# The first chunk of one expert is started from the early tokens, while the last block of tokens is still being routed

**Profiler page.** How to read it: one execution, slowest core, us unless ns; L and a number is a source line. 1 busy time by engine, 2 the same in 40 slices (tenths; PEclk the granted TensorE clock), 3 DMA queues, 4 the chain that set the end, 5 groups by cost and what they waited for, 6 DMA issues and landing times. The chain is left out here.

```text
span 1043.1 us, 17997 instructions
## 1 busy us (share of the span) xinstructions
PE 923.6 (89%) x5324; PEld 682.5 (65%) x5325; DVE 715.1 (69%) x2169; ACT 571.4 (55%) x1226; POOL 660.6 (63%) x622
## 2 busy tenths in 40 slices
PE   4498779999999999999999999999950699989996
PEld 1144658667667667666767766765820689978995
DVE  4979999999999999999999899950215311141210
ACT  2567778777678767667877767762201222141221
POOL 7699988987788878788788779650152311221221
PEclk9999989999999999999999999999975699999998
DMA  6711212112112111221111221110002621101100
GB/s 196 226 43 54 58 35 70 54 49 65 54 53 64 55 59 54 58 59 54 54 59 55 56 61 39 34 35 10 11 21 89 210 108 47 50 31 50 50 20 30
DMA packets 59093, 64.69 MB, mean 62 GB/s; under 512 B 8192, under 2 KB 42112, under 8 KB 59008
## 3 DMA queue, kind: packets, MB, share of 16 engines
q1 hardware_dynamic: 55088, 54.21, 17.1%
q0 software_dynamic: 3920, 9.48, 2.8%
HBM read 54.85 MB, written 9.60 MB: 62 GB/s over the span
## 5 line engine op out<-in xcount | busy, mean ns | idle before, releaser
L570 POOL TENSOR_TENSOR scores<-scores,below 128x576 f32<-128x576 f32 x144 | 199.5, 1413 | 94.5 <-ACT below L641 94.5
L912 PE MATMUL m_ps<-xT,w_sb 128*128 128x192 f32 x1152 | 199.6, 329 | 0.0
L912 PEld LDWEIGHTS m_ps<-xT,w_sb 128*128 128x128 f32 x1152 | 187.8, 192 | 0.0
L787 DVE MAX8 top<-upper 128x8 f32<-128x288 f32 x384 | 156.3, 449 | 14.7 <-POOL lower L529 14.4
L789 DVE MATCH_REPLACE8 upper<-top,upper 128x288 f32<-128x288 f32 x288 | 126.1, 443 | 0.0
L869 PEld LDWEIGHTS t_ps<-ident,probs 128*128 128x128 f32 x720 | 80.9, 142 | 66.0 <-issue 61.5
L869 PE MATMUL t_ps<-ident,probs 128*128 128x128 f32 x720 | 108.7, 282 | 14.7 <-ACT probsT L678 12.2
L649 ACT ACTIVATE probs<-scores,shift 128x576 f32<-128x576 f32 x144 | 112.3, 788 | 12.3 <-issue 7.8
L857 PE MATMUL s_ps<-k_sb,q_sb 64*64 64x288 f32 (+1 forms) x576 | 101.1, 458 | 18.4 <-POOL ident L537 6.4
L678 ACT COPY probsT<-t_ps 128x640 f32<-128x640 f32 x192 | 103.0, 563 | 17.9 <-PE t_ps L869 16.1
L578 POOL TENSOR_SCALAR probs<-probs,inverse 128x576 f32<-128x576 f32 x144 | 105.2, 751 | 7.5 <-DVE inverse L770 7.5
(11 more groups left out here) (161 smaller groups left out, 1755.8 us busy)
## 6 DMA issues: line engine op xcount, KB each, us to landing
k_sb<-keys_t SPq DMA_DIRECT2D x48, 288.0 KB, 2.9
v_sb<-values SPq DMA_DIRECT2D x48, 256.0 KB, 2.6
raw<-e_w SPq DMA_DIRECT2D x8, 1024.0 KB, 8.8
q_sb<-queries_t SPq DMA_DIRECT2D x48, 96.0 KB, 1.9
maxout_rows<-x_rows SPq DMA_DIRECT2D x18, 256.0 KB, 2.0
w_sb<-w SPq DMA_DIRECT2D x2, 1536.0 KB, 11.1
v_sb<-values SPq DMA_DIRECT2D x48, 32.0 KB, 2.6
stage<-w_t SPq DMA_DIRECT2D x1, 1536.0 KB, 8.8
```

The lines of the kernel that those rows point to most:

```text
L570: nc.gpsimd.tensor_tensor(scores[:, r % RING, i, :], scores[:, r % RING, i, :], below[:, i, :], ALU.subtract).then_inc(masked_ready, 1)
L787: nc.vector.max(best, src).then_inc(topk_step, 1)
L912: ins = nc.tensor.matmul(dst[:, a * BLK:(a + 1) * BLK], w_sb[:, w, c, (first + a) * P:(first + a + 1) * P], xT[:, m % 2, c, b % SPAN * BLK ...
```

**Starting point.**

| what | value |
|---|---|
| median of 3 runs (lowest, highest) | 1044.73 us (1041.93, 1044.95) |
| the profiled execution's own time, its span | 1044.69 us, 1043.1 us |
| mean granted clock of TensorE over the span | 0.966 |
| TensorE matmul busy | 923.6 us (89%) |
| VectorE, ScalarE, GpSimd busy | 715.1, 571.4, 660.6 us |
| TensorE busy in 780 to 800 us, in 800 to 820 us | 1.33 us, 3.32 us |
| granted clock of TensorE in 780 to 820 us | 0.50 |
| granted clock of TensorE in 700 to 760 us | 1.00 |

**Task.**

```python
def reference(q, k, v, w1, w2, w3, w_out, modality_id, w_gate, modality_bias, e_w1, e_w2):
    scores = q @ k.T / sqrt(64)                     # q, k, v: 4 x 8 x 576 x 64
    scores = where(scores >= kth_largest(scores, 32), scores, -1e9)
    x = softmax(scores) @ v                         # as 2304 rows of 512
    x = maximum(maximum(x @ w1, x @ w2), x @ w3) @ w_out        # 512 -> 768 -> 512
    logits = x @ w_gate + modality_bias[modality_id]            # 8 experts
    e = argmax(logits, axis=1); p = softmax(logits)[e]
    out = zeros((2304, 512))
    for i in range(8):
        mask = e == i                               # the rows of expert i
        out[mask] = p[mask] * (maximum(x[mask] @ e_w1[i], 0) @ e_w2[i])   # 512 -> 1024 -> 512
    return out
```

**Change tried.** The two blocks become one. The buffers of the attention are declared in an inner stack, and the experts' buffers lie in the places that it frees; the PSUM banks of the experts are those of the attention. The routing is done in two parts, of 15 and of 3 tiles. After the early part VectorE also picks the expert with the most early tokens (`pick_first`), and its first chunk of 384 early tokens is fetched, turned and worked through before the tables are known. Its weights are loaded in round 50. The late part is chosen, counted and placed in the course of this first chunk, and the loops over experts and chunks begin after it. The groups of the last rounds are put in another order. VectorE adds the ways of the last three units instead of GpSimd. At the start two weight loads are issued two rounds later. After its last expert, SyncE loads one expert more, which is not used. The diff, cut to its core (the bodies that only moved are left out):

```diff
-NCH = TOKENS // CH + E - 1
+NCH = TOKENS // CH + E
+FIRST_TURNS = ((), (0, 1), (2,))
+COUNT_LATE_AT = 2
+RUN_LATE_AT = 1
...
-LAST_PARTS = PARTS[:2] + [
-    [(1, ("T", 1)), (0, A[3]), (1, ("L", 1)), (0, A[4]), (0, A[5])],
-    [(1, ("Y", 2)), (1, ("X", 2)), (0, ("Y", 0)), (1, ("T", 2)), (0, ("X", 0)), (1, ("L", 2))],
-    [(0, ("T", 0)), (0, A[6]), (0, ("L", 0))] + [(0, g) for g in A[7:]],
+LAST_PARTS = PARTS[:1] + [
+    [(1, ("X", 1)), (1, ("Y", 2)), (0, A[2])],
+    [(1, ("X", 2)), (1, ("T", 1)), (0, A[3]), (1, ("L", 1))],
+    [(1, ("T", 2)), (0, A[4]), (1, ("L", 2)), (0, A[5])],
+    [(0, A[6]), (0, A[7])],
+    [(0, ("Y", 0)), (0, ("X", 0)), (0, A[8]), (0, ("T", 0)), (0, A[9]), (0, ("L", 0)), (0, A[10]), (0, A[11])],
     [(0, ("Y", 1)), (0, ("Y", 2)), (0, ("X", 1)), (0, ("X", 2))],
     [(0, ("T", 1)), (0, ("L", 1)), (0, ("T", 2)), (0, ("L", 2))]]
...
-CHOOSE_AT, COUNT_AT = ROUNDS, ROUNDS + 2
+COUNT_AT = LAST_START + RPB
+RECTIFY_LAST, TURN_LAST = COUNT_AT + 2, COUNT_AT + 3
+TURN_AT = {("T", 1): (0,), ("T", 2): (1,), ("L", 2): (2,)}
...
+def pick_first(nc, sh, part, link, ready):
+    star = sh.star[:, :]
+    link(nc.vector.tensor_copy(sh.seen[:, :], part.running[:, :, part.n - 1]))
+    link(nc.vector.tensor_reduce(sh.most[:, :], sh.seen[:, :], AX.X, ALU.max))
...
+    nc.vector.tensor_copy(sh.star_i[:, :], sh.star_f[:, :]).then_inc(ready, 1)
...
+        x_ps = [t_ps[:, 0:512], t_ps[:, 512:1024]]
+        h_ps = [s_ps[:, 0, :], s_ps[:, 1, :], o_ps[:, :]]
+        y_ps, count_ps = m_ps[0:2], m_ps[2]
...
         @block.sync
+                if r == 0:
+                    load_weights(wo_sb[:, :, :], w_out, w3o_in_sem)
+                elif r == 1:
+                    load_weights(w3_sb, w_in[WAYS], w3_in_sem)
+                    load_weights(wg_sb[:, :, :], w_gate, w3_in_sem)
+                elif r == COUNT_AT:
+                    sp.wait_ge(pv_done, ROUNDS)
+                    sp.wait_ge(star_ready, 1)
+                    load_expert(sp.value_load(shared.star_i[0:1, 0:1], min_val=0, max_val=E - 1))
...
             with sp.Fori(0, n_used) as a:
+                wait_apart(sp, passed2, low_ready, a * PIECES + PIECES)
+                load_expert(sp.value_load(act_i[0:1, 0, bass.ds(a + 1, 1)], min_val=0, max_val=E - 1))
...
         @block.gpsimd
+            write_list(nc, pool, shared, early, list_dram, range(EARLY))
...
+            pool.wait_ge(star_ready, 1)
+            for i in range(XT):
+                pool.wait_ge(x2_stored[i], 16 * (SUPERS - 1))
+            fetch(0, pool.value_load(shared.star_i[0:1, 1:2], min_val=0, max_val=E * CAP - CAP), EARLY)
+            second = pool.value_load(shared.star_i[0:1, 2:3], min_val=CH, max_val=E * CAP - CAP + CH)
+            keep_info(0)
+            write_list(nc, pool, shared, late, list_dram, range(EARLY, T))
+            pool.wait_ge(x_turned, SUBS)
+            for i in range(XT):
+                pool.wait_ge(x2_stored[i], 16 * SUPERS)
+            fetch(1, second)
+            store_rows(0)
+            pool.wait_ge(tables_ready, 1)
...
         @block.scalar
+                if r == RECTIFY_LAST:
+                    for n in range(PIECES):
+                        at.append(0.0)
+                        steps.append(lambda n=n: high_piece(0, n))
...
+            for f in range(FB2):
+                h_high_part(0, f)
+                if f == RUN_LATE_AT:
+                    gate_exp(nc, act, shared, late_part, late)
+            for n in range(SUBS):
+                out_rows(0, n)
+                for m in FIRST_TURNS[n]:
+                    x_high_part(1, m)
...
         @block.vector
+            choose_experts(nc, shared, early_part, early, link)
+            running_counts(nc, dve, early_part, early, link, s_ps[:, 0, :])
+            work_out_places(nc, dve, shared, early_part, early, link, s_ps[:, 0, :], shared.region)
+            pick_first(nc, shared, early_part, link, star_ready)
+            for m, u in LAST_UNITS:
...
+                nc.vector.tensor_tensor(hT[:, m % 2, first:first + 2, half * BLK:(half + 1) * BLK], both[0], both[1],
+                                        ALU.add).then_inc(ways_added, 1)
...
+            for n in range(PIECES):
+                if n == PIECES - 1:
+                    wait_apart(dve, passed, moe_ready, PLACE[SUPERS - 1, ("X", 1)] + 1)
+                low_piece(0, n)
+            x_low_part(0, range(SUBS))
+            link = linker(dve, late.step)
+            wait_apart(dve, passed, moe_copied, len(ORDER))
+            choose_experts(nc, shared, late_part, late, link)
+            for f in range(FB2):
+                h_low_part(0, f)
+                if f == RUN_LATE_AT:
+                    running_counts(nc, dve, late_part, late, link, count_ps)
+                    work_out_places(nc, dve, shared, late_part, late, link, count_ps, shared.base)
...
+            nc.vector.tensor_copy(rows_i[:, :], rows_f[:, :]).then_inc(tables_ready, 1)
+            for n in range(SUBS):
+                x_low_part(1, FIRST_TURNS[n])
...
         @block.tensor
+            for item in round_items(TURN_LAST):
+                moe_group(*item[1:])
+                for n in TURN_AT[item[2]] if item[2] in TURN_AT else ():
+                    turn_x(0, n)
+            pe.wait_ge(early.places_ready, 1)
+            wait_apart(pe, passed2, low_ready, PIECES // 2)
+            pe.wait_ge(x_low, SUBS)
+            for f in range(FB2):
+                hidden_products(0, f)
+                if f == COUNT_LATE_AT:
+                    wait_apart(pe, passed, moe_copied, len(ORDER))
+                    count_tokens(nc, pe, shared, late_part, late, count_ps)
+            wait_apart(pe, passed2, low_ready, PIECES)
+            for n in range(SUBS):
+                out_products(0, n)
+                for m in FIRST_TURNS[n]:
+                    turn_x(1, m)
             pe.wait_ge(tables_ready, 1)
             n_used = pe.value_load(totals_i[0:1, 0:1], min_val=1, max_val=E)
-            for n in range(SUBS):
-                turn_x(0, n)
```

More of the change, by code:

```diff
@@ L195, in __init__ @@
         self.one_hot = sb("one_hot", [P, T, E])
-        self.count = sb("count", [P, E, T])
-        self.running = sb("running", [P, E, T])
-        self.place = sb("place", [P, E, T])
         self.pos = sb("pos", [P, T])
         self.pos_u = sb("pos_u", [P, T], U32)
+        self.region = sb("region", [P, E])
+        self.index = sb("index", [P, E])
+        self.seen = sb("seen", [P, E])
+        self.most = sb("most", [P, 1])
+        self.star = sb("star", [P, E])
+        self.other = sb("other", [P, E])
+        self.skip = sb("skip", [P, E])
+        self.base = sb("base", [P, E])
+        self.star_f = sb("star_f", [1, 3])
+        self.star_i = sb("star_i", [1, 3], I32)
         self.row_start = sb("row_start", [1, E, NJ])
         self.chunk_id = sb("chunk_id", [1, NC1, E])
-        self.rank_id = sb("rank_id", [1, E, E])
+        self.rank_id = sb("rank_id", [1, E + 1, E])
+class Part:
+    def __init__(self, nc, ctx, run, lo, hi):
+        sb = lambda name: ctx.enter_context(nc.sbuf_tensor(f"{name}_{run}", [P, E, hi - lo], F32))
+        self.lo, self.hi, self.n = lo, hi, hi - lo
+        self.keep, self.count, self.running, self.place = sb("keep"), sb("count"), sb("running"), sb("place")
 class RouteSems:
@@ L264, in count_tokens @@
+def count_tokens(nc, pe, sh, part, sems, count_ps):
     pe.wait_ge(sems.one_hot_ready, 1)
-    hot = sh.one_hot[:, :, :].rearrange("p t e -> p (t e)")
-    nc.tensor.matmul(count_ps[:, 0:T * E], sh.later[:, :], hot, start=True, stop=True)
-    nc.tensor.matmul(count_ps[:, T * E:2 * T * E], sh.ones[:, :], hot, start=True, stop=True)\
+    hot = sh.one_hot[:, part.lo:part.hi, :].rearrange("p t e -> p (t e)")
+    n = part.n * E
+    nc.tensor.matmul(count_ps[:, 0:n], sh.later[:, :], hot, start=True, stop=True)
+    nc.tensor.matmul(count_ps[:, n:2 * n], sh.ones[:, :], hot, start=True, stop=True)\
@@ L313, in write_list, with program @@
     pool.wait_ge(sems.list_written, 16 * len(tiles))
-def attention_and_maxout(nc, qT, kT, v, w_in, w3T, w_out, w_gate, modality, bias, shared, x2_dram, list_dram):
+def program(nc, qT, kT, v, w_in, w3T, w_out, w_gate, modality, bias, e_w1, e_w2, shared, x2_dram, list_dram, out):
     with ExitStack() as ctx:
+        sem = lambda name: ctx.enter_context(nc.semaphore(name))
         sb = lambda name, shape, dt=F32: ctx.enter_context(nc.sbuf_tensor(name, shape, dt))
[L320 to L345, removed]
@@ new lines, in program @@
+        ident, logits, mod64 = shared.ident, shared.logits, shared.mod64
+        early_part, late_part = Part(nc, ctx, "early", 0, EARLY), Part(nc, ctx, "late", EARLY, T)
+        more = sb("more", [1, E, NJ])
+        amount = sb("amount", [1, E])
+        rem = sb("rem", [1, E])
+        used = sb("used", [1, E])
+        used_other = sb("used_other", [1, E])
+        rem_star = sb("rem_star", [1, E])
+        rem_other = sb("rem_other", [1, E])
```

(234 more changed lines are left out.)

457 lines of the change are left out of this document (140 added, 317 removed).

**After the run.** Run time went down by 4.2%.

The changed kernel takes 1000.13 us (median of 4 runs, 998.47 to 1002.66), the kernel before 1044.84 us in the same comparison. The ratio is 0.958, with a 95% interval of 0.955 to 0.961. The profiled execution took 1000.0 us at a span of 998.4 us, 44.7 us less than the span before.

What follows compares the result with a forecast made beforehand. TensorE was taken to bound both sides of a 46.9 us wait. A 42 us gain at the first product, less 3 us and 2 to 3 us of stalls, gave about 37 us: 1007 us, between 999 and 1018 us.

Steps and rivals of the forecast that it cites:

- a gain of 42 us at the first product: Between TensorE's last gate logits and the experts' first product: the 46.9 us wait shrinks to about 5 us.
- 5 to 6 us of new waits: Stalls set against the gain: 3 us of TensorE's time for late counting, 2 to 3 us for chunk 1's turns.
- The count 20 us earlier: End of the attention: reordered groups bring the early count some 20 us sooner, at about 728 us.
- The moved weight loads at the start: Kernel start: issuing these loads later could give or cost a few us.
- the late w3: Slower case: w3, two rounds later, delays GpSimd's weight differences and attention; near 1050 us, chance of slower 0.03.
- The first product at 778 us, set by the fetch: Start of the experts: list writes end near 754 us, fetching follows, first product about 5 us after the last logits.
- 24 us of fetching: Between the early list writes and the first product: 24 us, taken from 32 us before, partly shared with weight loads.
- The late counting between two of VectorE's parts of the hidden rows (`hTl`): First chunk: late counting in VectorE's queue costs 3 us of TensorE's time.
- The turns that end directly ahead of the second chunk: Before chunk 1's first product: its turns end directly ahead of it and cost 2 to 3 us.
- The lower clock of the first chunk: First chunk: 37.1 us against 34.8 us of the next under a lower clock; this 2.3 us was left in.

**Why the prediction was right.**

The forecast was 1007 us between 999 and 1018 us, from a gain of 42 us at the first product less 5 to 6 us of new waits. Measured were 1000.1 us, at the fast end. The mechanism was right: most of TensorE's wait between the last maxout groups and the experts went away, and its work stayed the same. The sum was some 7 us too low.

**The main cause.** Before, TensorE stood nearly idle for 46.9 us between its last gate logits (773.3 us) and the first product of an expert (820.2 us), while VectorE routed and GpSimd wrote the list, read it and gathered, one behind the other, with SyncE's weight loads from 795.9 us on beside the last of it. In the changed kernel these are 1.9 us (770.9 to 772.8 us): everything that the first chunk needs is made ready under the last maxout groups, and all that it does not need is done under the chunk itself. Three parts of this were undone singly. With the late routing and the tables ahead of the first chunk the kernel took 1014.8 us; with the weights loaded only after the last logits 1014.3 us; with the early count 20 us later 1020.1 us. These branches ran side by side, so their prices (15, 14 and 20 us) are not to be added: each shows how far its branch pushes the first product back (to 787.0, 784.9 and 790.8 us, from 772.8 us). The later count takes the weights' load with it, but there the fetch ended last, by 7.6 us. Two parts of the change were not run by themselves: the joining of the two blocks (before, nothing of the second block ran until 778.4 us, 5.1 us behind the last logits) and the sums that moved from GpSimd to VectorE.

**The count 20 us earlier: right in mechanism, low in size.** It came 27.2 us earlier (721.3 against 748.5 us). About 20.5 us are the reordered groups, as forecast: with their order put back the count came at 741.8 us. The other 6.7 us are the weight loads moved at the start: alone in the kernel before they brought the count 6.75 us forward.

**The moved weight loads at the start, forecast as a few us either way: a gain.** Put alone into the kernel before, they took 5.7 us off (1037.5 against 1043.2 us). The keys had waited 7.7 us behind 3 MB of weights that were needed later. The forecast had feared the opposite, that the late w3 would hold up the attention; that did not happen.

**"The first product at 778 us, set by the fetch": the step that failed.** The forecast let the 15 list writes end near 754 us, put 24 us of fetching behind them, and took the fetch for what ends last. The writes ended at 745.3 us, since the count was earlier than forecast, and the rows were ready at 765.9 us, just ahead of TensorE's first turn of them at 766.6 us. The wait that ended last was TensorE's own last tile: logits at 770.9 us, a turn, a copy and a subtraction, and the first product at 772.8 us, 5.2 us earlier than forecast. The fetch itself was priced well: from the end of the last write to the gathered rows there were 20.5 us, and a turn, a copy and a subtraction of some 2 us stand behind them.

**The late counting between two of VectorE's parts of the hidden rows (`hTl`), priced at 3 us: at most 0.7 us.** The 96 first products of the first chunk, with the count in their midst, took 17.35 us, against 16.64 us of an undisturbed chunk. Of the 0.7 us, 0.35 us are the matmuls of the count. VectorE fell behind between 779.7 and 782.0 us, and with three banks for the products TensorE did not wait for it.

**The turns that end directly ahead of the second chunk, priced at 2 to 3 us:** TensorE stood for 1.5 us.

**The lower clock of the first chunk, left in at 2.3 us: not paid there.** The granted clock in 760 to 800 us was 1.00, where it had been 0.75 and then 0.50. The chunk still took 36.95 against 37.07 us: its first products saved 1.6 us (17.35 against 18.96 us), and TensorE stood for 1.5 us behind the turns of the next chunk's rows. A lower clock came in the first chunk of the second expert instead, 0.90 and 0.93 in 880 to 900 us where that chunk had 1.00 before, and it took 1.35 us more; since variants with the change ran it at 1.00 in 37.5 us, and the kernel before with only its first loads moved took 39.2 us, that is no effect of the change.

**What the forecast did not have: the waits under the list writes.** In the last A groups ScalarE stood for 7.1 and 4.5 us, and TensorE with it: two A groups took 10.0 us, and the two Y groups behind them 9.1 us at a granted clock of 0.81. Without the 15 early list writes they took 5.45 and 7.0 us, the last logits ended 6.9 us earlier and the kernel took 993.6 us. These waits are why the last logits came only 2.4 us earlier, though the moved loads alone bring them 6.7 us forward. The first explanation for them, the 4 MB of weights that are loaded at that time, was wrong: with the load moved away they stayed at 5.0 and 5.8 us.

In part the range was kept by luck. The gain at the start (5.7 us) and the waits that had not been seen (6.4 us at the first product) nearly cancelled. What remained of the error was on the safe side: the first product 5.2 us earlier than forecast, and a first chunk that was no longer than before where 5 to 6 us more had been allowed; against that stand 1.35 us in the second expert and 1.2 us at the end.

**What to carry to other kernels.**

Where several preparations run one behind the other between two busy stages of one engine, ask of each what it needs at the least: a first piece of work that needs only early data can cover the rest. Price the branches singly and take the latest, and put TensorE's own remaining work among them; here it, and not the gather, set the start. At the start of a kernel, order loads by when they are needed where one queue carries them, as SyncE's did here: 3 MB ahead of the keys cost 5.7 us of 1043 us.

**What the runs showed of the hardware that was not expected.**

The 15 indirect writes from GpSimd move 8 bytes for each of 128 rows. Under them ScalarE stood still, with a releaser that the trace calls remote in nine of the ten waits told here. The waits ended 16 and 21 us behind the first write in the kernel before, 16 and 21 us in it with the start's loads moved, 15 and 20 us in the changed kernel, 13 and 19 us with the weights late, 14 and 20 us with the late routing ahead of the first chunk; without the writes there were none. With the weights late the DMA queues carried 1 GB/s meanwhile (733 to 749 us), so it is not their bandwidth. In the kernel before, the same waits fell on the copies of the last two tiles; in the changed one they fell on dense A groups. When the same A groups ran before the writes began (with the count 20 us later) they had no gap; under the writes ScalarE waited there for the expert's weights, so that run cannot tell whether the stop came at another place.

The Trainium skill, page "Runtime: NRT & Kernel Launch", section "Instruction fetch mechanics", says that each engine refills its instructions by a DMA queue of its own in blocks of 16 KiB, and that this is mostly hidden. The trace shows two instruction queues and agrees on the size for one of them: q8 moved 38 packets and 0.62 MB, 16.3 KB each; q14 moved 50 packets of 8 KB. It speaks against such refills as the cause of the waits: neither queue has a recorded packet from 750 to 785 us in the kernel before, where the waits ended at 770.75 and 775.73 us, nor from 719 to 752 us in the changed kernel, where they ended at 741.26 and 746.21 us. What the writes hold up stays open.
